# The last token tile's output in pieces of 384 and 128 columns, the last store issued by ScalarE

### What is the reference?

```python
def _moe2_ref(x, w_in, conv_w, w_out):          # x: (2, 768, 512)
    h = np.maximum(x @ w_in, 0.0)               # (2, 768, 1024)
    ...                                         # conv_out: 3-tap convolution along the tokens
    gate = 1.0 / (1.0 + np.exp(-conv_out))
    return (h * gate @ w_out).astype(np.float32)    # (2, 768, 512)
```

### Which lines change?

The last token tile's two pieces become 384 and 128 columns wide. SyncE issues all stores but the last; ScalarE issues the last one, after it has waited for its own eviction. TensorE's loop over the pieces is untouched, but takes its widths from the list.

```diff
 PIECES = [(b, it, 0, DM) for b in range(B) for it in range(ST)][:-1] + \
-    [(B - 1, ST - 1, 0, DM // 2), (B - 1, ST - 1, DM // 2, DM)]
+    [(B - 1, ST - 1, 0, 3 * DM // 4), (B - 1, ST - 1, 3 * DM // 4, DM)]
...
-            for i, (b, it, c0, c1) in enumerate(PIECES):
+            for i, (b, it, c0, c1) in enumerate(PIECES[:-1]):
                 sp.wait_ge(out_ready, i + 1)
                 sp.dma_start(out[b, it * P:(it + 1) * P, c0:c1], ob[:, i % 2, c0:c1])\
                     .then_inc(out_done[i % 2], 16)
...
                 nc.scalar.activation(ob[:, i % 2, c0:c1], psum[:, 4 + (B_W2 + i) % 4, 0:c1 - c0],
                                      ACT.Copy).then_inc(out_ready, 1)
 
+            i, (b, it, c0, c1) = len(PIECES) - 1, PIECES[-1]
+            act.wait_ge(out_ready, len(PIECES))
+            act.dma_start(out[b, it * P:(it + 1) * P, c0:c1], ob[:, i % 2, c0:c1]).then_inc(out_done[i % 2], 16)
+
```

### What does the profiler show before the change?

The page is one execution under the profiler, slowest core; times in us unless marked ns, Lnnn a source line. Parts: engine busy times, 40 slices in busy tenths (PEclk is TensorE's granted clock), DMA queues, the critical chain, the costliest instruction groups (busy, mean ns, idle before and its releaser), DMA issues.

```text
span 327.3 us, 6556 instructions
## 1 busy us (share of the span) xinstructions
PE 322.2 (98%) x2754; PEld 294.4 (90%) x2754; DVE 174.4 (53%) x266; ACT 146.0 (45%) x250; POOL 114.5 (35%) x132
## 2 busy tenths in 40 slices
PE   8999999999999999999999999999999999999996
PEld 4677888888889999999999999999999988888886
DVE  1555455554298489965434335899999970000000
ACT  2666554555677560000022226988888841010101
POOL 3666452223189887743388770000000000000000
PEclk9999999999999999999999999999999999999999
DMA  7986566452040002110013221111110002010101
GB/s 275 409 323 249 191 234 216 156 184 86 3 114 0 2 0 60 39 33 2 0 32 98 64 65 20 34 46 32 32 35 0 0 8 91 32 66 32 64 32 67
DMA packets 11262, 28.04 MB, mean 86 GB/s; under 512 B 1504, under 2 KB 1760, under 8 KB 11232
## 3 DMA queue, kind: packets, MB, share of 16 engines
q1 hardware_dynamic: 11232, 27.61, 24.6%
HBM read 24.46 MB, written 3.15 MB: 84 GB/s over the span
## 4 chain that ended last, share of the span: by engine, by line
PE 96%; POOL 1%; issue 1%; ACT 1%; DVE 0%; POOLq 0%; ACTq 0%
PE psum L412 85%; PE psum L503 4%; PE psum L472 3%; PE psum L488 2%; PE psum L512 2%; PE psum L448 1%; POOL wu_r L356 1%; DVE x_r L654 0%; DVE x_r L652 0%; POOL p_sb L977 0%; ACT wu_r L345 0%; ACT at_sb L775 0%; POOL warm L957 0%; ACT ob L943 0%; ACT x_f L782 0%
## 5 line engine op out<-in xcount | busy, mean ns | idle before, releaser
L412 PE MATMUL psum<-y_r,i_hi 128*128 128x384 f32 x256 | 64.9, 334 | 0.0
L412 PE MATMUL psum<-sg_r,vn_r 128*128 128x384 f32 x288 | 50.1, 334 | 0.0
L412 PEld LDWEIGHTS psum<-sg_r,vn_r 128*128 128x128 f32 x288 | 49.9, 188 | 0.0
L412 PEld LDWEIGHTS psum<-y_r,i_hi 128*128 128x128 f32 x256 | 46.2, 188 | 0.0
L412 PE MATMUL psum<-y_r,i_lo 128*128 128x384 f32 x128 | 42.8, 334 | 0.0
L892 ACT ACTIVATE y_r<-yw 128x384 fp32r<-128x384 f32 x16 | 8.4, 526 | 62.4 <-DVE yw L717 62.4
L412 PE MATMUL psum<-x_r,wu_r 128*128 128x384 f32 x192 | 35.9, 339 | 0.0
L412 PE MATMUL psum<-wv_r,x_r 128*128 128x512 f32 x144 | 35.3, 394 | 0.1
L412 PE MATMUL psum<-gated_r,wo_r 128*128 128x384 f32 x192 | 33.4, 334 | 0.0
L412 PEld LDWEIGHTS psum<-gated_r,wo_r 128*128 128x128 f32 x192 | 33.3, 188 | 0.0
L412 PEld LDWEIGHTS psum<-x_r,wu_r 128*128 128x128 f32 x192 | 33.0, 188 | 0.2
(11 more groups left out here) (86 smaller groups left out, 538.0 us busy)
## 6 DMA issues: line engine op xcount, KB each, us to landing
raw<-weights SPq DMA_DIRECT2D x29, 256.0 KB, 2.6
qk_sb<-qk SPq DMA_DIRECT2D x11, 656.0 KB, 6.3
v_sb<-v_win SPq DMA_DIRECT2D x12, 512.0 KB, 4.4
result<-ob SPq DMA_DIRECT2D x11, 256.0 KB, 2.0
raw_e<-weights SPq DMA_DIRECT2D x8, 256.0 KB, 6.8
qk_sb<-qk SPq DMA_DIRECT2D x2, 328.0 KB, 3.1
b_bc<-b_sg SPq DMA_DIRECT2D x1, 384.0 KB, 4.2
result<-ob SPq DMA_DIRECT2D x2, 128.0 KB, 1.8
```

Source lines behind the costliest of these rows:

```text
L412: last = nc.tensor.matmul(psum[0:m, bank, 0:n], stat(a, t), mov(b, t), start=(t == 0 and i == 0), stop=(t == tiles - 1 and i == 2))
```

### How fast was the old version?

| | before |
|---|---|
| median of three runs (lowest to highest) | 329.25 us (329.17 to 329.51) |
| the profiled execution's own time | 329.49 us |
| its span in the profile | 327.3 us |
| TensorE matmuls busy, share of the span | 322.2 us, 98% |
| ScalarE busy, share of the span | 146.0 us, 45% |
| granted TensorE clock | 1.00 |

### Faster or slower?

Change in run time: +0.26%.

| | before | after |
|---|---|---|
| median (lowest to highest) of ten runs each | 329.25 us (329.07 to 329.99) | 330.17 us (329.94 to 331.55) |
| ratio to before, 95% interval | | 1.0026 (1.0016 to 1.0036) |
| the profiled execution's own time, its span | 329.49 us, 327.3 us | 330.20 us, 328.0 us |
| TensorE matmuls busy | 322.2 us | 323.1 us |

The kernel became 0.26% slower by the ratio, whose interval stays clear of 1. This is the timeline of the kernel after, from 316 to 329 us: start, length, engine, work, and in brackets the idle time before it.

What follows compares the result with a forecast made beforehand. The prediction took TensorE to bound the kernel's end, with store and end following the last eviction. It summed 329.25 + 1.28 for the narrow piece - 0.21 saved = 330.3 us, range 329.0 to 333.0.

Steps and rivals of the forecast that it cites:

- The doubt about the straight line: Last 128-column piece on TensorE: its time would stay near the half piece's 2.87 us, not fall to 1.59 us.
- The price of a load: TensorE's weight loads of 128 columns: each estimated to occupy its path for 0.107 us, whatever the moving width.
- One term: Last 128-column piece on TensorE: staying near the half piece's 2.87 us, it would add 1.28 us to the path.
- The savings: Kernel end: last eviction from 0.38 to about 0.27 us, last store about 0.1 us less; 0.21 us in the sum.
- the case of no loss: Last pieces on TensorE: loads hide fully, only small savings remain, 329.05 us; chance of within 0.2% was 0.27.

### Why was the prediction right?

- **Main cause.** In the 128-column piece TensorE waits for its own weight loads. Each of the 24 matmuls has its own load of a stationary block of 128 columns of rounded float32; with those loads the matmuls come 0.112 us apart, though 128 columns can stream in 0.06 us. With the stationary block cut to 64 columns, and with it the rows of the result that a matmul writes, they came 0.060 us apart, the interval to the last eviction fell from 2.63 to 1.43 us, and the kernel took 328.89 us against 330.17 with the full blocks. With pieces of 320 and 192 columns the 192-column matmuls also came 0.112 us apart, so the moving width doesn't set that pace. The granted clock was 1.00 in the stretch from 318.86 to 325.68 us of the change's profiled execution, as it was with the smaller loads; its mean over the execution, 0.998, comes from the end, where TensorE had no work left (0.52 between 326.6 and 328.0 us). So the clock doesn't explain it.
- **The doubt about the straight line was right.** The forecast asked whether a piece's time falls in a straight line with its width. Full and half pieces had shown 5.44 and 2.87 us from eviction to eviction, which drawn on gives 1.59 us for 128 columns and no loss at all. The 384-column piece kept to the line (4.16 forecast, 4.19 measured); the 128-column piece did not (2.63). The price of a load was read from a slope, 189 ns for 128 columns against 109 ns for 32, as an estimate of 0.107 us; the measured pace is 0.112.
- **One term was too large.** The forecast let the narrow piece stay at the half piece's 2.87 us and added 1.28 us; measured was 1.07. The half piece's 0.120 us a matmul is most likely its own streaming, since it lies on the line between 0.175 us for 384 columns and 0.060 us for 128 columns with the halved load; that is just above the load's 0.112, so its interval was an upper bound. 24 times 0.112 is 2.69 us, the distance from the last 384-column matmul to the last 128-column one (322.68 to 325.37), and the eviction began 0.31 us after the narrow one instead of 0.37 after the wide one, which leaves the 2.63 measured.
- **The savings had the forecast size.** The last eviction fell from 0.38 to 0.28 us, and the stretch from the last issue to the end from 2.12 to 2.02 us. The second difference is as fine as the spans allow, but the three profiled kernels with a last store of 64 KB gave 1.96 to 2.03 us and the two with 128 KB 2.12 and 2.14. Together 0.2 us, as forecast, and 1.07 - 0.2 = 0.87 us, against 0.92 between the medians and a ratio of 1.0026.
- **What the range proves.** A range of 329.0 to 333.0 us held the case of no loss, 329.05 us, as well, so that the time fell into it says little; the intervals between the evictions carry the account. The forecast that the loss would exceed 0.2%, at a chance of 0.67, came true narrowly: the interval of the ratio reaches down to 1.0016.
- **ScalarE's own issue does nothing measurable.** Alone, with two pieces of 256 columns, it took 329.32 us against 329.20, ratio 1.0003 (0.9995 to 1.0012); the eviction's end released either engine within 0.03 us. The pieces alone, with SyncE's issue, took 330.44 us, ratio 1.0033 (1.0021 to 1.0045).
- **The notes beside it.** The Trainium skill, page TensorE: Matmul & The Clock Gate, section LDWEIGHTS, gives columns / 1.2 nanoseconds for a load, 107 ns for 128 columns and 53 ns for 64. The trace's pace of 112 ns under loads of 128 columns agrees with it to within 5 ns; the 60 ns under loads of 64 columns doesn't contradict it, but may be the streaming. The same page, section Back-to-back issue gap, gives about 81 ns a matmul for 128 moving columns in a stream of loads and matmuls; these rounded float32 operands measured 112, and the measurement decides.

### What carries over to other kernels?

In this kernel a matmul with a weight load of its own cost the longer of its streaming and of that load, so cutting the moving operand below the width at which both are equal saves nothing more in that piece, while the columns moved to the other piece cost their full streaming. Before making a last piece smaller to shorten the tail, set what the tail can give (here 0.2 us of eviction and store) against the loads that the narrow piece can't hide (here 1.07 us). The pace is read from the distance between starts. A load that starts later than the matmul before its own hints that loads set it; only a change of the load alone, or of the width alone, shows it.

One lever stays open. In each step of three matmuls the first two, high by high and high by low, have the same stationary block, and yet each has its own load: the matmuls at 324.14 and 324.25 us of the kernel after are such a pair, with loads at 324.08 and 324.19. Whether the second load can be left out, and what that would save, was not tried.

### What was not expected of the hardware?

The balance of streaming and load lies close under the half piece: matmuls of 256 columns came 0.120 us apart, and those of 192 and of 128 columns both 0.112 us. So the two halves of the kernel before already stood at nearly the smallest width that hides these loads. A store of 64 KB took 1.6 us to land where 256 KB took 2.0 us: with a quarter of the bytes it was only a fifth shorter.
